# Sign projections of an attention stage from raw data in 64x32 tiles, products in twos, and no set-up block

## What was changed

The projections take the raw float32 queries and keys, which lie doubled on 128 partitions, instead of the split ones. A weight tile has 12 columns for each side, and a projection of one head's half goes to its own 32 columns of the array: the four (two heads, two halves) of the queries are made together at step 5 of a pair, those of the keys at step 7. VectorE makes their signs in steps 5 to 8, two halves at each. The products are made for two key tiles in each odd step and none in the even ones. The raw tiles are doubled in the layout of the input, so one transfer fills 128 partitions where two did; the first loads are issued from two queues. The set-up block is gone, and its constants are made in the attention block.

```diff
-SIGNS_AT = {2: (0, 0, 0), 4: (0, 0, 1), 5: (0, 1, 0), 6: (0, 1, 1), 7: (1, 0, 0), 8: (1, 0, 1), 10: (1, 1, 0), 11: (1, 1, 1)}
-
-
-def attention(nc, ctx, qT, kT, v, proj, x_all, ident, load_routing, clear):
+
+Q_AT, K_AT = 5, 7
...
-    proj_hi = sb("proj_hi", [P, NBITS], F32R)
-    proj_lo = sb("proj_lo", [P, NBITS], F32R)
-
-    w_bits = {n: sb(f"w_bits_{n}", [P, KAUG], F32R) for n in ("q_hi", "q_lo", "k_hi", "k_lo")}
+    w_bits = sb("w_bits", [P, 2 * NBITS])
...
+    def load_rows(engine, raw, src, pair, a):
+
+        engine.dma_start(raw[pair % 2][a][:], src[2 * pair + a, :, :]).then_inc(s_qk[pair % 2][a], 16)
+
     @block.sync
     def _(sp):
-        sp.dma_start(proj_raw[0:D, :], proj).then_inc(s_const_ld, 16)
-        sp.dma_start(proj_raw[D:P, :], proj).then_inc(s_const_ld, 16)
+        load_rows(sp, q_raw, qT, 0, 0)
+        sp.dma_start(proj_raw[:], proj).then_inc(s_const_ld, 16)
+        load_rows(sp, q_raw, qT, 0, 1)
 
         def load_qk(pair, a):
-            p = pair % 2
-            for raw, src in ((q_raw[p][a], qT), (k_raw[p][a], kT)):
-                for half in range(2):
-                    sp.dma_start(raw[half * D:half * D + D, :], src[2 * pair + a, :, :]).then_inc(s_qk[p][a], 16)
+            load_rows(sp, q_raw, qT, pair, a)
+            load_rows(sp, k_raw, kT, pair, a)
 
         def load_v(pair):
             for a in range(2):
                 sp.dma_start(v_in[pair % 2][:, a, :, :],
                              v[2 * pair + a, :, :].rearrange("(t p) d -> p t d", p=P)).then_inc(s_v[pair % 2], 16)
 
-        for a in range(2):
-            load_qk(0, a)
         for a in range(2):
             load_qk(1, a)
         for pair in range(2):
             load_v(pair)
...
+        sp.wait_ge(s_constp, 4)
...
+                sp.wait_ge(s_z, 2 * pair + 4)
...
+        nc.gpsimd.memset(ident[:], 0.0).then_inc(s_constp, 1)
+        pool.wait_ge(s_constp, 1)
+        nc.gpsimd.affine_select(out=ident[:], in_=ident[:], compare_op=ALU.not_equal, fill=1.0, base=0,
+                                pattern=[[-1, P]], channel_multiplier=1).then_inc(s_constp, 1)
         nc.gpsimd.memset(ones[:], 1.0).then_inc(s_constp, 1)
+        nc.gpsimd.memset(zeros[:], 0.0).then_inc(s_constp, 1)
...
+            load_rows(act, k_raw, kT, 0, a)
+        for a in range(2):
+            act.wait_ge(s_qk[0][a], 32)
...
-        for n in w_bits.values():
-            const(nc.vector.memset(n[:].bitcast(F32), 0.0))
-        const(nc.vector.memset(thresh[0][BITS:P, :], -TINY))
-        const(nc.vector.memset(thresh[1][BITS:P, :], 0.0))
-        dve.wait_ge(s_const_ld, 32)
-        const(nc.vector.tensor_copy(proj_hi[:], proj_raw[:]))
+        for n in range(4):
+            const(nc.vector.memset(thresh[0][n * 32:n * 32 + 32, :], -TINY))
+            const(nc.vector.memset(thresh[1][n * 32:n * 32 + 32, :], 0.0))
         dve.wait_ge(s_const, n_const[0])
-        const(nc.vector.memset(thresh[0][BITS:BITS + NBITS, :], 0.0))
-        const(nc.vector.memset(thresh[1][BITS:BITS + NBITS, :], -TINY))
-        const(nc.vector.tensor_tensor(proj_lo[:], proj_raw[:], proj_hi[:].bitcast(F32), ALU.subtract))
-        dve.wait_ge(s_const, n_const[0])
-        for side_of, first_sign in (("q", 1.0), ("k", -1.0)):
-            for part, src in (("hi", proj_hi), ("lo", proj_lo)):
-                w = w_bits[f"{side_of}_{part}"]
-                for at, sign in ((BITS, first_sign), (BITS + NBITS, -first_sign)):
-                    const(nc.vector.tensor_scalar(w[:, at:at + NBITS], src[:].bitcast(F32), sign, None, ALU.mult))
+        for n in range(4):
+            const(nc.vector.memset(thresh[0][n * 32:n * 32 + NBITS, :], 0.0))
+            const(nc.vector.memset(thresh[1][n * 32:n * 32 + NBITS, :], -TINY))
+        dve.wait_ge(s_const_ld, 16)
+        for rows, first_sign in ((slice(0, D), 1.0), (slice(D, P), -1.0)):
+            for at, sign in ((0, first_sign), (NBITS, -first_sign)):
+                const(nc.vector.tensor_scalar(w_bits[rows, at:at + NBITS], proj_raw[rows, :], sign, None, ALU.mult))
...
-        def signs(pair, a, of_k, src, cols, n):
+        def signs(pair, a, of_k, src):
 
             aug = (q_aug, k_aug)[of_k][pair % 2][a]
-            nc.vector.tensor_scalar(aug[BITS:KAUG, cols], src, thresh[of_k][BITS:KAUG, :], (-1.0, MISMATCH)[of_k],
-                                    ALU.is_gt, ALU.mult).then_inc(s_bits, n)
+            for half in range(2):
+                at = 64 * a + 32 * half
+                nc.vector.tensor_scalar(aug[BITS:KAUG, half * HALF:half * HALF + HALF], src[at:at + 2 * NBITS, 0:HALF],
+                                        thresh[of_k][at:at + 2 * NBITS, :], (-1.0, MISMATCH)[of_k],
+                                        ALU.is_gt, ALU.mult).then_inc(s_bits, 1)
...
-        for a in range(2):
-            for of_k, src in enumerate(((scores[0], scores[1]), (turned, scores[0]))[a]):
-                dve.wait_ge(s_z, 4 * a + 2 * of_k + 2)
-                signs(0, a, of_k, src[BITS:KAUG, :, 0:HALF], slice(0, S), 2)
+            for of_k in range(2):
+                dve.wait_ge(s_z, 2 * a + of_k + 1)
+                signs(0, a, of_k, (side, pv)[of_k])
...
                 if pair + 1 < NPAIRS:
-                    if n in (1, 5):
-                        q_low(pair + 1, n // 4)
-                    if n in (3, 9):
-                        if n == 3 and pair > 0:
+                    if n in (3, 10):
+                        q_low(pair + 1, n // 6)
+                    if n in (1, 4):
+                        if n == 1 and pair > 0:
                             dve.wait_ge(s_sc, 12 * pair)
-                        q_augment(pair + 1, n // 6)
-                    if n in SIGNS_AT:
-                        a, of_k, half = SIGNS_AT[n]
-                        if n == 2 and pair > 0:
-                            dve.wait_ge(s_sc, 12 * pair)
-                        dve.wait_ge(s_z, 8 * pair + 8 + 4 * a + 2 * of_k + half + 1)
-                        signs(pair + 1, a, of_k, side[BITS:KAUG, 0:HALF], slice(half * HALF, half * HALF + HALF), 1)
+                        q_augment(pair + 1, n // 4)
+                    if n in (Q_AT, K_AT):
+                        dve.wait_ge(s_z, 2 * pair + 4 + n // K_AT + 1)
+                    if n in (Q_AT, Q_AT + 1, K_AT, K_AT + 1):
+                        signs(pair + 1, (n - Q_AT) % 2, n // K_AT, side)
...
-        def project(pair, a, of_k, half, dst):
-            x = (q_hl, k_lh)[of_k][pair % 2][a]
-            for part in ("hi", "lo"):
-                last = nc.tensor.matmul(dst, w_bits[f"{'qk'[of_k]}_{part}"][:], x[:, half * HALF:half * HALF + HALF],
-                                        start=part == "hi", stop=part == "lo")
+        def project(pair, heads, of_k, dst):
+
+            rows = slice(of_k * D, of_k * D + D)
+            for a in heads:
+                for half in range(2):
+                    at = 64 * a + 32 * half
+                    last = nc.tensor.matmul(dst[at:at + 2 * NBITS, 0:HALF], w_bits[rows, :],
+                                            (q_raw, k_raw)[of_k][pair % 2][a][rows, half * HALF:half * HALF + HALF],
+                                            start=True, stop=True, tile_position=(of_k * D, at))
             last.then_inc(s_z, 1)
 
         def side_free(g):
 
-            z = 8 * (1 + g // 12) + sum(n < g % 12 for n in SIGNS_AT) if g < STEPS - 12 else 8 * NPAIRS
-            pe.wait_ge(s_bits, z)
+            turns = (Q_AT < g % 12) + (K_AT < g % 12)
+            pe.wait_ge(s_bits, min(8 * (1 + g // 12) + 4 * turns, 8 * NPAIRS))
...
             if g % 12 < 2:
-                pe.wait_ge(s_bits, 8 * pair + 4 * a + 4)
+                pe.wait_ge(s_bits, 8 * pair + 8)
+                pe.wait_ge(s_qlo, 2 * pair + a + 1)
+                pe.wait_ge(s_khi, 2 * pair + a + 1)
+                pe.wait_ge(s_klo, 2 * pair + a + 1)
                 pe.wait_ge(s_qaug, 2 * pair + a + 1)
...
         pe.wait_ge(s_const, N_CONSTS)
-        pe.wait_ge(s_constp, 1)
+        pe.wait_ge(s_constp, 3)
         for a in range(2):
-            pe.wait_ge(s_qlo, a + 1)
-            for of_k, dst in enumerate(((scores[0], scores[1]), (turned, scores[0]))[a]):
-                if of_k == 1:
-                    pe.wait_ge(s_khi, a + 1)
-                    pe.wait_ge(s_klo, a + 1)
-                if (a, of_k) == (1, 1):
-                    pe.wait_ge(s_bits, 2)
-                for half in range(2):
-                    project(0, a, of_k, half, dst[0:KAUG, half, 0:HALF])
+            pe.wait_ge(s_qk[0][a], 32)
+            for of_k in range(2):
+                project(0, (a,), of_k, (side, pv)[of_k])
 
         for g in range(STEPS + TURN_LAG):
             pair, n = divmod(g, 12)
             if g < STEPS:
-                if g < 2:
-                    pe.wait_ge(s_bits, 8)
                 score(g)
             if 0 <= g - T_LAG < STEPS:
                 turn(g - T_LAG)
-            if 0 <= g - PV_LAG < STEPS:
```

(41 more changed lines are left out.)

## The computation

```python
q_bits = (np.einsum('bhsd,dk->bhsk', q, proj) > 0)
k_bits = (np.einsum('bhsd,dk->bhsk', k, proj) > 0)
q_bucket = np.sum(q_bits * powers, axis=-1)
k_bucket = np.sum(k_bits * powers, axis=-1)
mask = q_bucket[:, :, :, None] == k_bucket[:, :, None, :]
scores = scale * np.matmul(q, k.transpose(0, 1, 3, 2))
scores = np.where(mask, scores, -1000000000.0)
attn = softmax(scores)
attn_out = np.matmul(attn, v)
# then the experts:  out = p * (relu(x @ w1[e]) @ w2[e]), e one of 8, d_model 512, hidden 1024
# then the mixing:   y = w_tok_r @ (x cos(x w_theta)) + w_tok_i @ (x sin(x w_theta)); u = x + y
#                    result u + relu(u @ w_ch)
```

## Baseline

| | before |
|---|---|
| median of 3 executions | 774.79 us (774.62 to 774.95) |
| profiled execution, its time | 775.0 us |
| profiled execution, its span | 773.0 us |
| TensorE matmul busy | 669.9 us (87%) |
| VectorE busy | 421.8 us (55%) |
| ScalarE busy | 339.9 us (44%) |
| GpSimd busy | 334.3 us (43%) |
| mean granted TensorE clock | 0.921 of full speed |
| TensorE busy from 100 to 200 us, within attention | 97.82 of 100 us |
| last transposes of attention start (L440) | 280.53 us |

### Its profile

How to read it: one execution, slowest core, us unless ns; L and a number is a source line. 1 busy time by engine, 2 the same in 40 slices (tenths; PEclk the granted TensorE clock), 3 DMA queues, 4 the chain that set the end, 5 groups by cost and what they waited for, 6 DMA issues and landing times. The chain is left out here.

```text
span 773.0 us, 10437 instructions
## 1 busy us (share of the span) xinstructions
PE 669.9 (87%) x3758; PEld 536.1 (69%) x3759; DVE 421.8 (55%) x563; ACT 339.9 (44%) x528; POOL 334.3 (43%) x204
## 2 busy tenths in 40 slices
PE   2899999999999979306799999999766899979998
PEld 1766666666666659306699988998544688768886
DVE  5767868677686421512455455652259985542222
ACT  2666666666666623103255334551145454622200
POOL 3552835638351125361464446650056636633300
PEclk9899999999999985556989999999978999989999
DMA  7603370633706026244746667611162202122311
GB/s 175 165 2 100 113 211 11 202 91 121 211 7 233 1 96 253 87 163 137 247 156 209 212 240 244 237 62 56 58 244 68 68 1 69 55 82 82 109 42 55
DMA packets 51504, 96.10 MB, mean 124 GB/s; under 512 B 17152, under 2 KB 17152, under 8 KB 51456
## 3 DMA queue, kind: packets, MB, share of 16 engines
q1 hardware_dynamic: 49536, 89.16, 35.7%
q0 software_dynamic: 1920, 6.29, 2.3%
HBM read 69.23 MB, written 26.21 MB: 123 GB/s over the span
## 5 line engine op out<-in xcount | busy, mean ns | idle before, releaser
L880 POOL TENSOR_TENSOR w_lo<-stage,w_hi 128x1024 fp32r<-128x1024 f32 x28 | 85.2, 3060 | 91.6 <-ACT w_hi L875 91.6
L242 ACT COPY probs_t<-turned 128x768 f32<-128x768 f32 x96 | 76.7, 799 | 72.1 <-PE turned L417 70.8
L306 DVE TENSOR_REDUCE neg_max<-scores 128x1 f32<-128x768 f32 x96 | 91.6, 955 | 26.0 <-PE scores L408 21.9
L250 ACT ACTIVATE probs<-scores,neg_max 128x768 f32<-128x768 f32 x96 | 87.0, 906 | 23.9 <-DVE neg_max L306 23.9
L429 PE MATMUL pv<-probs_t,v_in 128*64 128x384 f32 x384 | 82.3, 510 | 0.9 <-DVE out_t L313 0.8
L969 PE MATMUL up<-xt_hi,w_hi 128*128 128x256 f32 x256 | 75.4, 295 | 8.1 <-issue 6.1
L417 PE MATMUL turned<-ident,probs 128*128 128x128 f32 x576 | 79.7, 275 | 0.6 <-ACT probs_t L242 0.6
L969 PE MATMUL up<-xt_hi,w_lo 128*128 128x256 f32 x256 | 74.8, 292 | 0.0
L969 PE MATMUL up<-xt_lo,w_hi 128*128 128x256 f32 x256 | 74.8, 292 | 0.0
L417 PEld LDWEIGHTS turned<-ident,probs 128*128 128x128 f32 x576 | 69.2, 142 | 6.3 <-issue 2.9
L1307 PE MATMUL y<-z_hi,wt_hi 128*128 128x512 f32 x144 | 57.9, 402 | 8.9 <-POOL wt_lo L1091 6.0
(11 more groups left out here) (196 smaller groups left out, 1455.0 us busy)
## 6 DMA issues: line engine op xcount, KB each, us to landing
stage<-in_w SPq DMA_DIRECT2D x64, 512.0 KB, 4.6
wt_raw<-in_w_tok SPq DMA_DIRECT2D x12, 768.0 KB, 4.5
x_slots<-zeros SPq DMA_DIRECT2D x7, 1024.0 KB, 6.8
y_slots<-zeros SPq DMA_DIRECT2D x7, 1024.0 KB, 8.7
q_raw<-in_qT SPq DMA_DIRECT2D x32, 192.0 KB, 4.2
k_raw<-in_kT SPq DMA_DIRECT2D x32, 192.0 KB, 4.5
x_in<-x_slots SPq DMA_DIRECT2D x10, 512.0 KB, 5.2
y_slots<-y_out SPq DMA_DIRECT2D x8, 512.0 KB, 2.8
```

The costliest lines, as they stand in the source:

```text
L242: nc.scalar.copy(probs_t[j % 2][:, a, :, t % 3 * P:(t % 3 + 1) * P].rearrange("k (b n) q -> k b n q", b=2), turned[:, :, 0:HALF].rearrange ...
L250: nc.scalar.activation(probs[g % 3][:].rearrange("p (b n) -> p b n", b=2), scores[g % 2][:, :, 0:HALF], ACT.Exp, bias=neg_max[:, pair, a, ...
L306: nc.vector.tensor_reduce(neg_max[:, pair, a, t:t + 1], scores[g % 2][:, :, 0:HALF], AX.XY, ALU.max, negate=True).then_inc(s_max, 1)
L880: name.tensor_tensor(w_lo[w][:, r, :], stage[:, r, :], w_hi[w][:, r, :].bitcast(F32), ALU.subtract).then_inc(done, 1)
```

## Expected

TensorE was taken as attention's limit at 2.35 us a step, with the copy of `turned` a loop just under it. Start 4, signs 7 and waits 4 summed to 15 us less: 760 us, range 750 to 769.

## On the chip

Run time went down by 0.9%.

The changed kernel took 768.37 us (median of 4, 767.2 to 769.33) against 774.87 us (median of 4, 774.62 to 776.78): 0.991 of the time before, interval 0.9888 to 0.9932. That is 6.5 us less where 15 were forecast; the time lies just inside the stated range of 750 to 769 us.

The account below looks back on a forecast made before the run.

Parts of the forecast that it names:

- the products in twos: Attention loop: pairing saves one tile-shape change, some 0.14 us in two steps; even plus odd together 4.7 us, about nothing gained.
- the sum of the odd step: Attention's odd step, which takes two key tiles of products, becomes about 2.9 us.
- The loop that makes the even step: Attention: ScalarE must copy out the one PSUM tile `turned` before the next transposes, holding the even step to 1.8 us.
- Signs: Attention projections: four 64x32 tiles side by side in about 0.7 us, twice a pair; 1 us less a pair, 7 in all.
- Waits of the projections: Attention: projections' waits for `side`, 4.1 us, mostly go, since projections no longer follow turn_out directly.
- Start: First q load to first scores: loads start about 1.5 us sooner from two queues, signs wait for raw data only; 4 us less.
- the same eight halves: Start: signs wait for raw data only, though VectorE keeps as many halves to work on as before.
- VectorE's signs in twos: Attention: VectorE's signs now come as pairs of halves; slack was expected to hide that.

## Review

### Why the prediction was wrong

The direction was right and the size was not: 6.5 us were won where 15 were forecast. The main cause is the products in twos. The prediction said of a pair of steps with them: "Together 4.7 us, as before: about nothing". Two bare steps took 4.83 us, 1.80 in the even and 3.03 in the odd, against 4.70 us before. Over the six head pairs in the middle that is 6 x 6 x 0.13 = 4.7 us, with the last pair 0.4 and the tail 0.65 us more: nearly 6 us. The change with one key tile in every step instead ended attention 2.9 us sooner than the change as made (766.15 us, 2.2 us less), although 3.0 us of new waits come up only then (products that wait for VectorE's copy of the last output, behind its signs): together 5.9 us, the same loss. Of the 8.5 us that are missing, the start accounts for 2.0 more.

The step that failed is the sum of the odd step, taken as about 2.9 us; it measured 3.03, and these 0.13 us are the whole loss in two steps. These rows of the kernel before, which the prediction does not show, give 0.74 (transposes, 264.53 - 263.79) + 1.45 (two tiles of products, 276.23 - 274.78) + 0.82 us (scores, 263.79 - 262.97) = 3.01 us.

```profile
262.97 0.62 PE L408 MATMUL scores<-k_aug,q_aug 76*128 76x384 f32 x2
...
263.79 0.81 PE L417 MATMUL turned<-ident,probs 128*128 128x128 f32 x6
...
264.53 0.87 PE L429 MATMUL pv<-probs_t,v_in 128*64 128x384 f32 x4
...
274.78 1.51 PE L429 MATMUL pv<-probs_t,v_in 128*64 128x384 f32 x8 [0.75 <-DVE out_t L313]
...
276.23 0.49 PE L438 MATMUL side<-v_sum,ones 128*128 128x128 f32 x2
```

The loop that makes the even step was named rightly: transposes, then ScalarE's copy of 0.80 us out of the only PSUM tile for them, 1.80 us in all. With half of the copy left out the even step fell to 1.48 us, by as much as the copy, the odd one stayed at 3.03, and attention ended 14.6 us sooner. So taking products of 0.80 us out of an even step returned 0.55, and putting them into the odd one cost 0.68. TensorE's own work in two steps did fall by the saved change of shape, 0.15 us, but it now waits 0.27 us for the copy in every even step.

Point by point:

- **Signs, forecast 7 us.** Eight projections at 0.31 us net became two groups of four small tiles at 0.76 us: 2.48 to 1.52 us a head pair, 0.96 less, as forecast. Four 64x32 tiles side by side, eight instructions, take the time of one key tile of products and its change of shape. The Trainium skill, TensorE: Matmul & The Clock Gate, section "Measured speedup vs the span model", says that small tiles packed side by side take little more than one matmul; the trace agrees: the eight instructions started in two groups of four, 0.02 us from the first to the last of a group and 0.33 us from group to group.
- **Waits of the projections, forecast up to 4 us.** TensorE's 4.1 us of waiting for the normalised output became 0.3 us of another wait. Right.
- **Start, forecast 4 us.** VectorE's first copy for the first pair came 3.75 us sooner (5.84 for 9.59 us), the first scores 2.64 us and the first turn of probabilities 2.0. With the set-up block put back alone the first scores came 1.90 us later again, so the block was most of it. The second head's data were there at 7.4 us, but the scores started at 17.6: VectorE had become the whole chain. With two of its copies moved to ScalarE the first scores came 2.13 us sooner and the kernel took 765.68 us. The prediction took VectorE's work on the signs as unchanged, "the same eight halves". Before, it made them in four instructions of 768 columns, 0.94 us apart; now it makes eight of 384, and two of them take 1.29 us; from its first copy to the first scores 11.75 us pass, where 10.64 passed before. First two rows of before, then two of the changed kernel:

```profile
16.37 1.01 DVE L300 TENSOR_SCALAR q_aug<-scores,thresh_q 12x768 fp32r<-12x768 f32 x1
...
17.31 1.01 DVE L300 TENSOR_SCALAR k_aug<-scores,thresh_k 12x768 fp32r<-12x768 f32 x1
```

```profile
8.86 1.25 DVE L305 TENSOR_SCALAR q_aug<-side,thresh_q 12x384 fp32r<-12x384 f32 x2
...
10.15 1.25 DVE L305 TENSOR_SCALAR k_aug<-pv,thresh_k 12x384 fp32r<-12x384 f32 x2
```

- **From the first scores to the first turn** 0.66 us more were lost: the matmuls of the first scores started 0.32 us apart, where they started 0.18 us apart before.
- **VectorE's signs in twos, taken as hidden.** They were: TensorE's waits for signs in the loop came to 0.3 us, and an odd step with a projection takes 3.79 us, the bare 3.03 and the projection's 0.76. With one key tile of products in every step they were not: there the copy of the output behind two signs made TensorE wait 3.0 us.
- **Free time in the even steps, not seen.** The prediction saw that the even step waits and did not ask what could be put there. The change places all its extras (projections, turned outputs) in odd steps, where they cost in full. With the turned outputs moved to even steps the kernel took 762.74 us, with the projections too 759.86 us. And the products in twos alone, on the kernel before, whose projections stood mostly in even steps, were a gain: 771.36 us against 775.51 in the same comparison.

The account closes: up to the first turn 2.0 us gained; the six middle pairs 32.33 to 31.33 us each, 6.0; the first pair (28.05 to 27.61) 0.4 gained and the last 0.4 lost; 0.65 lost in the tail: 7.4 us at the routing, against 6.0 in the profiled spans and 6.5 timed. In a middle pair 0.96 us were won by the signs and 0.68 by the waits and 0.78 lost by the products in twos, which leaves 0.14 of the 1.00 us open. The profiled execution's last stage was 1.1 us longer than before, which explains most of the difference to the span.

### What to carry to other kernels

When work is moved from one step to another, price both steps from rows and to the second decimal: the one that gives it up falls only to the next loop's floor, the one that takes it pays in full, and a difference of 0.13 us comes back up to 48 times. Where a step is held by such a floor, fill it with the extras that must be done anyway before paying for them elsewhere; here three constants were worth some 8 us. When data arrive sooner, ask which engine's queue of work stands between them and the first useful step, and in how many instructions it does that work.

### What the hardware showed that was not expected

- Going to products in 64-wide tiles and back costs about 0.15 us: a key tile of products alone between full-size neighbours takes 0.80 us, each of four in a row about 0.65. The Trainium skill, TensorEngine Tiling (Array Packing), section "Key Properties", says that changing the tiling mode drains the engine; the trace agrees with a pause of that size.
- VectorE's scaled subtraction of 64x768 elements took 0.95 us alone and 2.45 us beside GpSimd's subtraction, which had started 0.41 us before it and ended 0.82 us before it. The Trainium skill, SBUF — State Buffer, section "Who interferes with whom", puts this down to a port pair that one of the two holds for a whole instruction; this trace agrees. Beside GpSimd's scaled copy, which reads one tile and not two, it did not wait so: it took 1.20 us where two copies had been moved to ScalarE and 0.96 us in the kernel before (at 23.10 us), and ended before the scaled copy did. There the measurement decides. Starting GpSimd's subtraction sooner removed 1.25 us.
- Right after an idle time of 8.7 us the scores' matmuls of 384 columns started 0.32 us apart (384 columns in 0.32 us are 1.2 GHz at one column a cycle), though the granted clock in that stretch reads 1.00; in steady state they start 0.17 to 0.18 us apart. The column of granted clock did not show this slow stretch. What brought it on is open: with the products in twos alone it came after 1.7 us of idle time, and in the kernel before, after 1.8 us, it did not.
- A copy of 128x768 elements out of PSUM took 0.80 us on ScalarE, one of 128x384 took 0.48.
